# Fused attention and two feed-forward stages: a third raw q/k buffer, GpSimd splitting k, and new orders in the early slots

## The edit

- `qk_raw` has three buffers in place of two, and `v_raw` two in place of one; each has its own semaphore.
- In the queue of loads, a slot issues the bias rows of job n + 2 ahead of the q/k load where they come from on-chip memory, and v is loaded for job n + 2 in place of n + 1; v of job 1 is loaded before slot 0.
- From job 10 on, GpSimd forms the low part of k, behind `split_v` and ahead of the normalisation of the slot. It waits for VectorE's low part of q of the same job.
- In slots whose job has two tiles, VectorE takes `reciprocal(n)` ahead of the `pt_lo` subtractions. In sparse slots whose job has fewer than five tiles it takes it before the place of `split_k`.
- In sparse slots TensorE does the first two score tiles of job n + 1 ahead of `output(m)`, not behind it.

```diff
+QK_RING = 3
+LATER = FIRST[0] + 1
+K_FIRST = LATER
...
+        def need_split(eng, n):
+            need(eng, q_split, n + 1)
+            if n < K_FIRST:
+                need(eng, k_split, n + 1)
+            else:
+                eng.wait_ge(k_split_pool, n - K_FIRST + 1)
...
             def load_qk(x):
-                need(sp, upper_done, x - 1)
-                need(sp, qk_split, 2 * (x - 1))
+                need(sp, upper_done, x - QK_RING + 1)
+                need_split(sp, x - QK_RING)
...
             def load_v(x):
-                need(sp, v_split, x)
+                need(sp, v_split, x - 1)
...
             load_qk(2)
+            load_v(1)
             load_w1(0)
...
+                if n + 2 < HEADS:
+                    load_bias(n + 2, cum_row[n + 2:n + 3, :, :].bitcast(F32))
                 if n != FIRST[0] - 1 and live(n + prepared(n) + 1):
                     load_qk(n + prepared(n) + 1)
-                if live(n + 1):
-                    load_v(n + 1)
-                if n + 2 < HEADS:
-                    load_bias(n + 2, cum_row[n + 2:n + 3, :, :].bitcast(F32))
-                elif live(n + 2):
+                if live(n + 2):
+                    load_v(n + 2)
+                if n + 2 >= HEADS and live(n + 2):
...
+            def split_k(x):                                   # on GpSimd
+                pool.wait_ge(lower_done, x + 1)
+                pool.wait_ge(q_split, x + 1)
+                pool.wait_ge(v_split, x if x >= LATER else x - 1)
...
+                nc.gpsimd.tensor_tensor(qk_st[x % 2][DH:P, 3, 0:hi], qk_raw[x % QK_RING][DH:P, 0:hi],
+                                        qk_st[x % 2][DH:P, 1, 0:hi].bitcast(F32), ALU.subtract).then_inc(k_split_pool, 1)
...
                 if live(n):
                     split_v(n)
+                if live(n + 1) and n + 1 >= K_FIRST:
+                    split_k(n + 1)
                 for k in range(tile_count(n)):
                     normalise(n, k)
...
             def split_k(x):                                   # on VectorE
+                if x >= K_FIRST:
+                    return
...
                 neg_scores(n, 2)                              # VectorE, slots 0 to 8
+                if tile_count(n) == 2:
+                    reciprocal(n)
                 for k in range(tile_count(m)):
                     pt_lo_sub(m, k)
-                reciprocal(n)
+                if tile_count(n) > 2:
+                    reciprocal(n)
...
+                if tile_count(n) < QT:                        # VectorE, slots 9 to 24
+                    reciprocal(n)
                 split_k(n + 1)
...
-                reciprocal(n)
+                if tile_count(n) == QT:
+                    reciprocal(n)
...
                 share(n, 2)                                   # TensorE, slots 9 to 24
-                output(m)
                 for k in first_scores(n + 1):
                     scores(n + 1, k)
+                output(m)
```

More of the change, by code:

```diff
@@ L220, in program @@
             start = nc.sbuf_base
-            qk_raw = [sb(f"qk_raw{b}", [P, 2 * SEQ], F32) for b in range(2)]
+            qk_raw = [sb(f"qk_raw{r}", [P, 2 * SEQ], F32) for r in range(QK_RING)]
             qk_st = [sb(f"qk_st{b}", [P, 4, SEQ], F32R) for b in range(2)]
-            v_raw = sb("v_raw", [P, QT, DH], F32)
+            v_raw = [sb(f"v_raw{b}", [P, QT, DH], F32) for b in range(2)]
             v_st = [sb(f"v_st{b}", [P, QT, 2 * DH], F32R) for b in range(2)]
@@ L301, in program @@
         tail_zero = sem("tail_zero")
-        qk_loaded = [sem("qk_loaded0"), sem("qk_loaded1")]
+        qk_loaded = [sem(f"qk_loaded{r}") for r in range(QK_RING)]
         bias_loaded = [sem("bias_loaded0"), sem("bias_loaded1")]
-        v_loaded = sem("v_loaded")
-        upper_done, lower_done, qk_split = sem("upper_done"), sem("lower_done"), sem("qk_split")
+        v_loaded = [sem("v_loaded0"), sem("v_loaded1")]
+        upper_done, lower_done, q_split = sem("upper_done"), sem("lower_done"), sem("q_split")
+        k_split, k_split_pool = sem("k_split"), sem("k_split_pool")
         v_hi_done, v_split = sem("v_hi_done"), sem("v_split")
@@ L402, in load_qk @@
             def load_qk(x):
-                need(sp, upper_done, x - 1)
-                need(sp, qk_split, 2 * (x - 1))
-                dst, src = qk_raw[x % 2][:, :], qk[head(x), :, :]
+                need(sp, upper_done, x - QK_RING + 1)
+                need_split(sp, x - QK_RING)
+                dst, src = qk_raw[x % QK_RING][:, :], qk[head(x), :, :]
                 if keys(x) < SEQ:
@@ L408, in load_qk @@
                     src = src.rearrange("p (a n) -> p a n", a=2)[:, :, 0:keys(x)]
-                sp.dma_start(dst, src).then_inc(qk_loaded[x % 2], 16)
+                sp.dma_start(dst, src).then_inc(qk_loaded[x % QK_RING], 16)
             def load_v(x):
-                need(sp, v_split, x)
+                need(sp, v_split, x - 1)
                 js = tiles(x)[-1] + 1
-                sp.dma_start(v_raw[:, 0:js, :], v[head(x), :, 0:js * DH].rearrange("p (j d) -> p j d", d=DH)
-                             ).then_inc(v_loaded, 16)
+                sp.dma_start(v_raw[x % 2][:, 0:js, :], v[head(x), :, 0:js * DH].rearrange("p (j d) -> p j d", d=DH)
+                             ).then_inc(v_loaded[x % 2], 16)
             def load_bias(x, src):
@@ L537, in upper @@
             def upper(x):
-                pool.wait_ge(qk_loaded[x % 2], 16 * (x // 2 + 1))
+                pool.wait_ge(qk_loaded[x % QK_RING], 16 * (x // QK_RING + 1))
                 need(pool, score_done, TB[max(x - 1, 0)])
@@ L542, in upper @@
                 nc.gpsimd.tensor_scalar(qk_st[x % 2][0:DH, 0:2, 0:cols],
-                                        qk_raw[x % 2][0:DH, :].rearrange("p (a n) -> p a n", a=2)[:, :, 0:cols],
+                                        qk_raw[x % QK_RING][0:DH, :].rearrange("p (a n) -> p a n", a=2)[:, :, 0:cols],
                                         1.0, 1.0, ALU.mult, ALU.mult).then_inc(upper_done, 1)
+            def split_k(x):
+                pool.wait_ge(lower_done, x + 1)
+                pool.wait_ge(q_split, x + 1)
+                pool.wait_ge(v_split, x if x >= LATER else x - 1)
+                if x < LATER:
+                    pool.wait_ge(prob_done, TB[x - 1])
+                hi = keys(x)
+                nc.gpsimd.tensor_tensor(qk_st[x % 2][DH:P, 3, 0:hi], qk_raw[x % QK_RING][DH:P, 0:hi],
+                                        qk_st[x % 2][DH:P, 1, 0:hi].bitcast(F32), ALU.subtract).then_inc(k_split_pool, 1)
             def normalise(n, k):
@@ L548, in normalise @@
                     pool.wait_ge(rden_done, n + 1)
+                    if live(n + 1):
+                        need(pool, k_split_pool, n + 2 - K_FIRST)
                 i = tiles(n)[k]
@@ L554, in split_v @@
             def split_v(n):
-                pool.wait_ge(v_loaded, 16 * (n + 1))
+                pool.wait_ge(v_loaded[n % 2], 16 * (n // 2 + 1))
                 need(pool, pv_done, n - 1)
                 js = tiles(n)[-1] + 1
-                nc.gpsimd.tensor_scalar(v_st[n % 2][:, 0:js, 0:DH], v_raw[:, 0:js, :], 1.0, 1.0, ALU.mult, ALU.mult
+                nc.gpsimd.tensor_scalar(v_st[n % 2][:, 0:js, 0:DH], v_raw[n % 2][:, 0:js, :], 1.0, 1.0, ALU.mult, ALU.mult
                                         ).then_inc(v_hi_done, 1)
                 pool.wait_ge(v_hi_done, n + 1)
-                nc.gpsimd.tensor_tensor(v_st[n % 2][:, 0:js, DH:2 * DH], v_raw[:, 0:js, :],
+                nc.gpsimd.tensor_tensor(v_st[n % 2][:, 0:js, DH:2 * DH], v_raw[n % 2][:, 0:js, :],
                                         v_st[n % 2][:, 0:js, 0:DH].bitcast(F32), ALU.subtract).then_inc(v_split, 1)
@@ L608, in lower @@
             def lower(x):
-                act.wait_ge(qk_loaded[x % 2], 16 * (x // 2 + 1))
+                act.wait_ge(qk_loaded[x % QK_RING], 16 * (x // QK_RING + 1))
                 need(act, score_done, TB[max(x - 1, 0)])
@@ L613, in lower @@
                 nc.scalar.activation(qk_st[x % 2][DH:P, 1:3, 0:cols],
-                                     qk_raw[x % 2][DH:P, :].rearrange("p (a n) -> p a n", a=2)[:, :, 0:cols],
+                                     qk_raw[x % QK_RING][DH:P, :].rearrange("p (a n) -> p a n", a=2)[:, :, 0:cols],
                                      ACT.Copy).then_inc(lower_done, 1)
@@ L921, in split_q @@
                 lo, hi = queries(x)
-                nc.vector.tensor_tensor(qk_st[x % 2][DH:P, 0, lo:hi], qk_raw[x % 2][DH:P, SEQ + lo:SEQ + hi],
-                                        qk_st[x % 2][DH:P, 2, lo:hi].bitcast(F32), ALU.subtract).then_inc(qk_split, 1)
+                nc.vector.tensor_tensor(qk_st[x % 2][DH:P, 0, lo:hi], qk_raw[x % QK_RING][DH:P, SEQ + lo:SEQ + hi],
+                                        qk_st[x % 2][DH:P, 2, lo:hi].bitcast(F32), ALU.subtract).then_inc(q_split, 1)
             def split_k(x):
+                if x >= K_FIRST:
+                    return
```

(6 more changed lines are left out.)

## The program it belongs to

```python
# q, k, v: (4, 8, 576, 64) f32; s: (4, 8, 576)
scores = q @ k.T / 8
cum = cumsum(maximum(s, 0)); bias = -(cum[..., :, None] - cum[..., None, :])
scores = where(causal, -1e9, scores + minimum(bias, 0))
attn = exp(scores - max); attn = attn / (sum(attn) + 1e-9)
x = (attn @ v) as (2304, 512)                      # heads side by side
h = maximum(maximum(x @ w1, x @ w2), x @ w3)       # 512 -> 768
y = h @ w_out                                      # 768 -> 512
out = ((y @ w_a) * (y @ w_b)) @ w_out2             # 512 -> 1536 -> 512
```

## Baseline

| | |
|---|---|
| median of 3 runs | 952.14 us (951.43 to 952.89) |
| profiled execution | 951.92 us, span 950.1 us |
| TensorE busy | 912.9 us (96%) |
| VectorE busy | 646.6 us (68%) |
| ScalarE busy | 482.0 us (51%) |
| GpSimd busy | 337.4 us (36%) |
| granted TensorE clock | 1.0 throughout |

### One profiled run, no edit

How to read it: one execution, slowest core, us unless ns; L and a number is a source line. 1 busy time by engine, 2 the same in 40 slices (tenths; PEclk the granted TensorE clock), 3 DMA queues, 4 the chain that set the end, 5 groups by cost and what they waited for, 6 DMA issues and landing times.

```text
span 950.1 us, 16866 instructions
## 1 busy us (share of the span) xinstructions
PE 912.9 (96%) x5992; PEld 896.2 (94%) x5992; DVE 646.6 (68%) x1375; ACT 482.0 (51%) x1071; POOL 337.4 (36%) x453
## 2 busy tenths in 40 slices
PE   4689899999999999999999999999999999999998
PEld 3588889999999999999999999999999999999998
DVE  7789788877766757664226588877567675676750
ACT  4778677776565665654224445443344442444420
POOL 7778555444334243341000424232133422234200
PEclk9999999999999999999999999999999999999999
DMA  4644322222221121200030342312132111121101
GB/s 135 222 152 139 99 88 67 68 71 88 66 64 59 42 90 62 64 8 22 8 122 14 105 155 78 100 57 73 41 132 67 45 56 70 53 63 50 45 1 67
DMA packets 32225, 71.42 MB, mean 75 GB/s; under 512 B 3600, under 2 KB 18032, under 8 KB 32112
## 3 DMA queue, kind: packets, MB, share of 16 engines
q1 hardware_dynamic: 32144, 70.36, 23.3%
HBM read 60.40 MB, written 9.88 MB: 74 GB/s over the span
## 4 chain that ended last, share of the span: by engine, by line
PE 93%; issue 2%; DVE 2%; ACT 1%; POOL 1%; DMA 1%; SPq 0%; DVEq 0%; ACTq 0%; POOLq 0%
PE bank L1433 28%; PE bank L1308 24%; PE bank L1440 16%; PE bank L1328 8%; PE bank L1259 6%; PE bank L1289 6%; PE bank L1275 5%; POOL soft L551 0%; DVE soft L956 0%; ACT soft L622 0%; DMA qk_raw<-in_qk 0%; DVE w_lo L934 0%; ACT qk_st L613 0%; DVE xs_lo L977 0%; DMA x_raw<-in_s 0%
## 5 line engine op out<-in xcount | busy, mean ns | idle before, releaser
L551 POOL TENSOR_SCALAR soft<-soft,rden 128x576 f32<-128x576 f32 (+4 forms) x160 | 102.2, 656 | 217.0 <-DVE rden L942 217.0
L1308 PE MATMUL bank<-xs_hi,w_hi 128*128 128x256 f32 (+1 forms) x576 | 173.9, 302 | 2.0 <-DVE xs_lo L977 1.4
L1308 PE MATMUL bank<-xs_hi,w_lo 128*128 128x256 f32 (+1 forms) x576 | 170.7, 296 | 0.0
L1308 PE MATMUL bank<-xs_lo,w_hi 128*128 128x256 f32 (+1 forms) x576 | 170.6, 296 | 0.0
L956 DVE CUSTOM_DVE_ANT_0 soft<-bank,causal 64x576 f32<-64x576 f32 (+4 forms) x160 | 85.1, 540 | 46.2 <-PE bank L1259 45.0
L622 ACT ACTIVATE soft<-soft,neg_max 64x576 f32<-64x576 f32 (+4 forms) x160 | 95.9, 600 | 36.3 <-DVE neg_max L956 35.0
L1308 PEld LDWEIGHTS bank<-xs_hi,w_hi 128*128 128x128 f32 x576 | 109.3, 190 | 3.5 <-DVE xs_lo L977 1.6
L1308 PEld LDWEIGHTS bank<-xs_lo,w_hi 128*128 128x128 f32 x576 | 109.5, 190 | 1.1
L1308 PEld LDWEIGHTS bank<-xs_hi,w_lo 128*128 128x128 f32 x576 | 109.4, 190 | 0.0
L965 DVE TENSOR_TENSOR pt_lo<-bank,pt_hi 128x320 fp32r<-128x320 f32 (+4 forms) x160 | 76.1, 488 | 47.2 <-ACT pt_hi L629 45.4
L1259 PE MATMUL bank<-qk_st 128*128 128x256 f32 (+4 forms) x384 | 93.1, 359 | 14.8 <-DMA qk_st<-cum_row 9.8
(11 more groups left out here) (127 smaller groups left out, 2193.5 us busy)
## 6 DMA issues: line engine op xcount, KB each, us to landing
qk_raw<-in_qk SPq DMA_DIRECT2D x32, 576.0 KB, 3.9
raw_even<-in_w SPq DMA_DIRECT2D x18, 512.0 KB, 3.6
raw_odd<-in_w SPq DMA_DIRECT2D x17, 512.0 KB, 3.3
w_raw<-in_w SPq DMA_DIRECT2D x16, 384.0 KB, 3.5
v_raw<-in_v SPq DMA_DIRECT2D x32, 160.0 KB, 2.2
y_raw<-y_dram SPq DMA_DIRECT2D x3, 1536.0 KB, 7.2
outT<-o_stage SPq DMA_DIRECT2D x24, 192.0 KB, 1.9
qk_raw<-in_qk SPq DMA_DIRECT2D x8, 256.0 KB, 3.3
```

What stands on the lines that cost most here:

```text
L551: nc.gpsimd.tensor_scalar(part, part, rden[n % 2][:, i:i + 1], 1.0, ALU.mult, ALU.mult).then_inc(prob_done, 1)
L1308: ins = nc.tensor.matmul(up_ps[g][:, 0:width1(c)], up1_w(w, f, g, kc), x[:, kc, 0:width1(c)], start=(kc == 0 and at == 0), stop=(kc == KC ...
```

## Measured

The edit saved 0.71% of the run time.

The changed kernel takes 945.39 us (median of 6 runs, 945.1 to 946.64), against 952.46 us for the kernel before in the same comparison. The ratio is 0.9929 with a 95% interval of 0.9917 to 0.9942: 7.1 us faster. The profiled execution took 946.19 us, span 944.6 us; that of the kernel before took 951.92 us, so the two profiles are 5.7 us apart and not 7.1.

What follows compares the result with a forecast made beforehand. The prediction took TensorE to bound nearly the whole span, so only its idle time could be won. Its terms summed as 952.1 - 8 - 3 = 941.1 us; it forecast 941 us, range 937 to 948 us.

Steps and rivals of the forecast that it cites:

- 8 us won in the half-density slots: Between 60 and 200 us: next scores ahead and a relieved VectorE win 8 of 9.4 us of TensorE's P·V waits.
- 3 us in the first 60 us: First 60 us: loads, two-tile reciprocals and normalisation come sooner, winning 3 of 9.2 us of TensorE's waits.
- GpSimd's new work would cost nothing: Half-density slots: the low part of k, about 1.6 us on GpSimd, should hide because GpSimd mostly waits for reciprocals there.
- a gap of 0.7 us on TensorE: Mean TensorE wait before the P·V product, 60 to 200 us; the next job's first scores were to cover it.
- the four score matmuls at 290 ns or more each: Next job's first score tiles, ahead of the P·V product: four matmuls, each 290 ns or more, covering most waits.
- the strongest way to a slower kernel: In 15 sparse slots, scores wait for GpSimd's low part of k, 1 us late each: 15 us added, about 957 us.

## Looking back

### Why the prediction was right in direction and range, and wrong in two of its steps

**The sum.** It was 8 us won in the half-density slots and 3 us in the first 60 us, 941 us. Measured: 945.39 us, inside the range of 937 to 948 us and 4.4 us above the point. The half-density slots won 7.25 us (between the P·V copies of jobs 7 and 24), close to the 8 us. The first 60 us lost 1.15 us (job 7 at 50.98 us, before 49.83). The term that failed is the early one, 3 us won against 1.15 lost. The second failed step is that GpSimd's new work would cost nothing: it cost about 3 us, and without it the half-density slots take 171.61 us against 182.33 before, 10.7 us won. So the near hit of 8 is in part luck: more was to be had there than the prediction took, and GpSimd's work took it back.

**The main cause.** The gain comes from two pieces that need each other: TensorE does the next scores ahead of the P·V product, and GpSimd takes the low part of k from VectorE. A kernel with these two alone took 945.71 us, ratio 0.9926, as good as the whole change (945.39 us, 0.9929). In the eight steps from job 15 to 23, these two take 84.62 us against 90.51 us before. The order alone takes 88.21 us (whole kernel 950.41 us). The whole change without the order takes 87.81 us (950.8 us), and without GpSimd's part 88.20 us (949.71 us). So each missing piece leaves a slot at 10.98 to 11.03 us, against 11.31 before and 10.58 with both. TensorE's waits on the P·V product in these eight steps were 4.5 us before, 1.9 us with either piece missing, and none with both; a P·V product that does not stand behind a wait is also shorter, 1.71 us in place of 1.94. GpSimd's part without the new order was measured only together with the rest of the change, the buffers and loads included.

**Why they need each other.** The prediction took the wait as a gap of 0.7 us on TensorE that the scores, or VectorE's relief, could each fill. It also priced the four score matmuls at 290 ns or more each; they overlap, and all four take 0.46 us of TensorE's time. And the gap is a point in a round: the P·V product releases the copy and the addition of its halves, then VectorE's subtractions and reductions of the next slot, and these release the next P·V product. With the order alone, VectorE ran without a break to 0.10 us before the P·V product; it set the length of the slot. The waits show where the round runs: before, VectorE stood 12.1 us in the eight steps for scores that lay behind the P·V product; with the order alone it stands for none of them, but 11.0 us for ScalarE's copy of that product. With VectorE relieved and the old order it still stands 11.9 us for the scores, and its wait for ScalarE's high parts grows from 3.7 to 7.3 us. Giving VectorE less to do shortens the round, giving TensorE other work takes the scores out of it, and each buys about 0.3 us of a slot. Together they bring the round under TensorE's own work: 84.6 us for the eight steps in every kernel that has both, and 84.63 us when the low part of k isn't formed at all. That is the floor of this order of work: TensorE is busy 84.4 of the 84.7 us.

**The early reciprocals.** The prediction said that earlier reciprocals and loads would save 3 of 9.2 us of waits in the first 60 us. The wait on normalised tiles did fall, from 3.1 to 1.0 us. But the P·V waits rose from 2.7 to 7.2 us and those on reduced scores from 3.4 to 7.4 us. With the reciprocals put back, job 7 came at 49.78 us, the loads and the third buffer being in place: the loss was the reciprocals'. (The whole kernel took 944.76 us so, 0.6 us less, with overlapping intervals; the mark of job 7 is the evidence, 50.98 to 51.27 us in four kernels with the early reciprocals, 49.46 to 49.87 in the four without.) Two things came with them. The reciprocal waits for ScalarE's exponentials and stands ahead of the `pt_lo` subtractions, so in two of the five slots from 18 to 37 us the P·V product started 0.2 us later behind ScalarE's high part (1.28 and 1.30 us, with the reciprocals put back 1.09 and 1.08). And GpSimd, which normalises sooner, now forms its low part of the weights at the same time as VectorE: three such instructions of VectorE took 1.26, 1.10 and 1.10 us, with the reciprocals put back 0.69 us each, and the next scores were reduced later. How the 1.15 us divide between the two was not tried. The loads did what they were meant to and still gained nothing by job 7: of 11.2 us of waits for the bias rows, which the prediction left out of its terms, 8.9 us stayed with the reciprocals put back, but the waits on normalised tiles rose from 3.1 to 4.7 us, and job 7 came at 49.78 us against 49.83.

**GpSimd's price.** The prediction held that GpSimd's work, put at 1.6 us (it measured 1.43 us), would hide, since it mostly waits for reciprocals. That is true in five-tile slots and false for the jobs with three tiles (8 to 15). With the low part of k left out the kernel took 942.33 us, 3.1 us less, and in the profiles all of it lies between jobs 7 and 15. So what the prediction gave as the strongest way to a slower kernel, scores that wait for GpSimd's low part of k, was a real mechanism: the scores did start 0.20 to 0.22 us behind GpSimd's subtraction in slots 10 to 13. It cost 3 us and not 15, for the five-tile slots did not pay. (The prediction's own terms for that way, 952.1 - 9.4 + 15, add up to 957.7 us and not 957.) VectorE was held up by GpSimd's subtraction as well: an addition of 0.16 us, which the change puts beside it, took 1.04 us on average. How the 3 us divide between that and the wait of the scores was not tried.

**The rest of the change.** The third q/k buffer, the second v buffer, the load order and the moved reciprocals of three-tile jobs together win 1.1 us from job 7 to 24, and the early reciprocals take 1.15 us away; which of them wins is open.

### What to carry to other kernels

A wait on the critical engine that repeats once a slot is often one point of a round through several engines: filling it with other work gives only what the round gives back, so time the round (a mark per slot) with each piece alone and with both. Before an instruction is moved ahead on a helper, ask what it waits for itself and whose work it moves along: here an earlier reciprocal pushed back the subtractions behind it, and it brought GpSimd's work onto VectorE's. An engine that looks idle on average is not free at the moment when the others need its result.

### What the runs showed of the hardware

A VectorE instruction can be held until a GpSimd instruction ends. The addition of a constant on 128x5 elements, both ends in on-chip memory, took 160 ns on average from 62 to 127 us in the kernel before, 1044 ns in the changed kernel and 172 ns with GpSimd's subtraction left out. The groups of VectorE in that stretch, changed kernel:

```profile
L973 DVE TENSOR_SCALAR sums_eps<-sums 128x5 f32<-128x5 f32 x7 | 7.3, 1044 | 0.4 <-ACT soft L654 0.3
```

and with the low part of k left out:

```profile
L970 DVE TENSOR_SCALAR sums_eps<-sums 128x5 f32<-128x5 f32 x7 | 1.2, 172 | 0.6 <-ACT soft L651 0.3
```

Six of the seven additions begin while GpSimd's subtraction runs, and each ends 0.02 to 0.04 us behind it: in slot 11 GpSimd's subtraction runs from 76.76 to 78.19 us and VectorE's addition from 77.00 to 78.22 us; in slot 12 they end at 87.65 and 87.68 us. The seventh, at 125.33 us, begins when GpSimd's has ended, and takes 0.17 us. Where the reciprocals of the three-tile jobs stay in their old place, with the new order and GpSimd's part and nothing else, the additions take 240 ns on average: they begin near the end of GpSimd's subtraction or behind it, and the new place puts them near its start. VectorE's subtractions with an operand in PSUM were not touched: one of 128x384 from 65.57 to 66.13 us, beside a GpSimd subtraction from 65.21 to 66.09 us, took 0.56 us, the mean of its kind in the kernel before too (557 ns). The Trainium skill, "SBUF — State Buffer", section "Who interferes with whom", says that `tensor_scalar` can enter a mode with two ports that contends with GpSimd, that whichever of the two comes first holds the shared ports for its whole instruction, and that the other is blocked and not slowed. The six ends agree.

The subtraction of two operands that both lie in SBUF, on-chip memory, is delayed too: VectorE's low part of the weights, 128x512, took 1.26 us beside one of GpSimd that had begun 0.01 us ahead of it, and 0.69 us alone. Earlier in the changed kernel VectorE's began first, at 20.96 us against 21.02: it took 0.69 us, and GpSimd's took 1.23 us in place of 0.72.
